# Reordering two places of TensorE's loop in a fused attention and mixture-of-experts kernel

**Trace summary.** One profiled execution on the slowest core, in us unless ns is written; L12 is line 12 of the kernel. 1 busy time (PEld: TensorE's weight loads), 2 busy tenths in 40 slices (PEclk: granted clock), 3 DMA queues, 4 the chain that ended last, 5 costly groups with the idle time before them and its releaser, 6 DMA issues.

```text
span 856.8 us, 16713 instructions
## 1 busy us (share of the span) xinstructions
PE 814.5 (95%) x5089; PEld 688.6 (80%) x5090; DVE 491.4 (57%) x1592; ACT 439.3 (51%) x1031; POOL 431.4 (50%) x588
## 2 busy tenths in 40 slices
PE   7879999999999999998999898999999999999995
PEld 4668888888888888887888776888788888888884
DVE  5698787888778888688886751143623141421120
ACT  5665566665566665555655534264736353523221
POOL 6766885777858777586863604040534030310000
PEclk9989999999999999999999998999999999999998
DMA  9522233322233222322114656172856271111110
GB/s 335 194 88 63 76 98 100 112 76 76 76 109 101 100 76 75 94 91 72 53 38 162 233 194 236 37 228 63 282 172 189 72 241 37 26 49 37 43 37 22
DMA packets 38256, 95.64 MB, mean 112 GB/s; under 512 B 4909, under 2 KB 6957, under 8 KB 38192
## 3 DMA queue, kind: packets, MB, share of 16 engines
q1 hardware_dynamic: 30000, 74.88, 26.3%
q0 software_dynamic: 4160, 12.61, 3.9%
q10 hardware_dynamic: 4032, 7.37, 2.9%
HBM read 80.14 MB, written 15.76 MB: 112 GB/s over the span
## 4 chain that ended last, share of the span: by engine, by line
PE 79%; DVE 6%; ACT 4%; issue 4%; POOL 2%; SPq 2%; DMA 2%; ACTq 1%; DVEq 0%; POOLq 0%
PE XB L1597 15%; PE HB L1568 15%; PE HB L1748 14%; PE bank L1771 11%; PE bank L1777 5%; PE bank L1506 3%; PE bank L1757 3%; PE bank L1530 2%; PE bank L1528 2%; PE bank L1494 2%; PE bank L1495 2%; PE HB L1614 2%; DVE LTl L1119 1%; ACT WH L824 1%; PE bank L1730 1%
## 5 line engine op out<-in xcount | busy, mean ns | idle before, releaser
L637 POOL DMA_INDIRECT out<-yr,ids x28 | 28.3, 1009 | 214.7 <-issue 209.7
L719 ACT ACTIVATE prob<-prob,nmax 128x260 f32<-128x260 f32 (+1 forms) x192 | 93.3, 489 | 71.4 <-DVE nmax L1040 71.4
L1377 DVE TENSOR_TENSOR hTl<-bank,hTh 128x512 fp32r<-128x512 f32 x54 | 36.7, 688 | 138.3 <-ACT hTh L941 136.1
L527 POOL TENSOR_SCALAR prob<-prob,rinv 128x132 f32<-128x132 f32 (+1 forms) x192 | 73.7, 395 | 33.5 <-DVE rinv L1057 23.2
L523 POOL TENSOR_TENSOR prob<-prob 128x256 f32<-128x256 f32 x80 | 59.6, 745 | 61.0 <-ACT prob L719 60.6
L627 POOL TENSOR_TENSOR WL<-est,WH 128x1024 fp32r<-128x1024 f32 x24 | 58.4, 2456 | 62.5 <-ACT WH L824 62.4
L1212 DVE TENSOR_TENSOR WL<-est,WH 128x1024 fp32r<-128x1024 f32 x40 | 50.1, 1286 | 46.0 <-ACT WH L824 45.8
L947 ACT ACTIVATE yr<-bank,gates 128x512 f32 (+1 forms) x28 | 19.3, 688 | 106.6 <-PE bank L1777 101.0
L1040 DVE CUSTOM_DVE_ANT_0 prob<-bank,mask 128x260 f32<-128x260 f32 (+1 forms) x192 | 70.1, 401 | 5.7 <-POOL iota8i L501 3.3
L935 ACT ACTIVATE hbuf<-HB 128x512 f32<-128x512 f32 x54 | 32.1, 596 | 78.9 <-PE HB L1748 78.8
L824 ACT CAST WH<-est 128x1024 fp32r<-128x1024 f32 x64 | 63.3, 1045 | 15.2 <-issue 11.8
(11 more groups left out here) (206 smaller groups left out, 2049.3 us busy)
## 6 DMA issues: line engine op xcount, KB each, us to landing
est<-w SPq DMA_DIRECT2D x64, 512.0 KB, 4.9
kraw<-kT SPq DMA_DIRECT2D x24, 528.0 KB, 3.6
qraw<-qT SPq DMA_DIRECT2D x24, 512.0 KB, 4.6
xs<-routed ACTq DMA_DIRECT2D x28, 257.0 KB, 2.8
vt<-v SPq DMA_DIRECT2D x24, 256.0 KB, 2.6
routed<-padrow SPq DMA_DIRECT2D x8, 257.0 KB, 3.0
wst<-w_in SPq DMA_DIRECT2D x4, 512.0 KB, 7.3
parked<-w_outT SPq DMA_DIRECT2D x4, 512.0 KB, 9.3
```

The lines of the kernel that those rows point to most:

```text
L527: pool.tensor_scalar(prob[:, h, divided(a)], prob[:, h, divided(a)], rinv[:, h:h + 1], 1.0, ALU.mult, ALU.mult).then_inc(normed, 1)
L719: act.activation(prob[:, h, scored(a)], prob[:, h, scored(a)], ACT.Exp, bias=nmax[:, h:h + 1], scale=-1.0, accum_out=esum[:, h, 0:1]).then ...
```

**Timings so far.**

- median of three: 858.41 us
- the profiled execution, its own time: 858.53 us
- its span in the profile: 856.8 us
- granted TensorE clock, mean: 0.986
- TensorE matmul busy: 814.5 us, 95%
- VectorE, ScalarE, GpSimd busy: 57%, 51%, 50%
- TensorE in the chain that ended last: 79%

**Computes.**

```python
def _attn_ref(q, k, v, n_sink, window):          # 4 batches, 8 heads, 768 positions, head size 64
    scores = scale * np.matmul(q, k.transpose(0, 1, 3, 2))
    keep = is_sink | in_window
    scores = np.where(keep, scores, -1000000000.0)
    scores = scores - np.max(scores, axis=-1, keepdims=True)
    a = np.exp(scores)
    a = a / (np.sum(a, axis=-1, keepdims=True) + 1e-09)
    return np.matmul(a, v).astype(np.float32)

def _moe_ref(x, w_in, w_out, g_ln):               # 512 -> 1024 -> 512
    h = x @ w_in
    e = np.exp(h - np.max(h, axis=-1, keepdims=True))
    solu = h * (e / (np.sum(e, axis=-1, keepdims=True) + 1e-09))
    mu = np.mean(solu, axis=-1, keepdims=True)
    var = np.mean((solu - mu) ** 2, axis=-1, keepdims=True)
    ln = (solu - mu) / np.sqrt(var + 1e-06) * g_ln
    return (ln @ w_out).astype(np.float32)
```

**Change tried.** In the loop, the scores of the last pair of heads come ahead of the transposes of the first four heads' probabilities, and the first four SoLU transposes come between the third and the last pair's value products. The work is the same, and the other engines' programs are not changed.

```diff
@@ iteration(t, att, moe, x2, row, i) of TensorE @@
                 if row:
                     rank(t - 2)
                 if att:
+                    qk(a, 3, par, i)
                     flip(a, 0)
-                    qk(a, 3, par, i)
                 if x2:
                     m2(t - 1, 0, 36)
                 if att:
...
                 if att:
                     flip_sinks(a)
-                    for p in range(HP):
+                    for p in range(HP - 1):
                         pv(a, p, par)
                 if moe:
                     flip_solu(t, 0)
                 if att:
+                    pv(a, HP - 1, par)
                     sinks(a)
                 if moe:
                     flip_solu(t, 1)
```

**Effect.** New time over old: 1.0049, so close to no change.

The changed kernel is slower: 861.94 us (median of six; 861.15 to 863.62) against 857.62 us before (median of six; 856.01 to 859.19), a ratio of 1.0049 with a 95% interval of 1.0035 to 1.0064. That is 4.3 us. The profiled execution took 863.62 us, the longest of the six, with a span of 861.9 us. The mean granted clock was 0.974 in it and 0.986 in the profile before, but from 90 to 460 us it was 1.00 in both, so the clock does not explain the loop's difference.

A forecast was written before the change was run, and what follows sets the result against it. TensorE, 95% busy, was taken to bound the loop; about 0.3 us saved in some 17 ordinary iterations (5 us), less 1.2 us at batch starts, gave -4 us, 854.4 us. Predicted 854.3 us, range 850.5 to 859.0.

The forecast's parts named there:

- SoLU transposes earlier start the next first layer 0.2 us sooner: Next iteration's first layer: its 0.33 us wait, released last by VectorE's lower SoLU half, shrinks by 0.2 us, 0.15 after masks.
- the scores put ahead save 0.15 us of the first transposes' wait of 0.21 us: Fourth probability transpose, waiting 0.21 us for GpSimd's normalising: last scores put ahead fill the time, saving 0.15 us.
- strongest counter-case: Every iteration: later copy of first transposes delays exponentials and second transposes by 0.4 us; about 862 us; slower given 0.11.
- 0.05 to 0.06 us of each gain are taken back by VectorE's masks: Masks limit both slits' gains: 0.15 us counted of 0.21 at first transposes, 0.15 of 0.2 at first layer.
- 0.4 us lost at each start of a batch: Three batch starts: first transposes end 0.4 us later, delaying SoLU exponentials and TensorE's 0.86 us wait; 1.2 us together.

**Why the prediction was wrong.**

The forecast was 854.3 us, 4 us faster; the kernel became 4.3 us slower. The forecast wanted to close two slits of TensorE (short idle times that recur in each iteration): one where the next tile's first layer starts, one in the first probability transposes. Both were closed. Each was paid back, one of them at a place that the forecast had no term for, and a third wait opened.

**Main cause.** The change closes 0.59 us of idle time per ordinary iteration and opens 0.86 us of other idle time. TensorE gained 0.31 us at the first layer and 0.28 us at the first transposes. It lost 0.36 us to two more passages between 64-wide and 128-wide matmuls, 0.23 us to a new wait at the second transposes, and 0.27 us (0.21 us at the median of 14 iterations) to new waits of the scores for masks. The iteration, measured between starts of `xTh` (the copy of the finished attention output, which is the input of the first layer), grew by 0.23 us at the median, from 18.43 to 18.66. Each half alone cost less: 858.27 us with only the scores ahead and 859.47 us with only the SoLU transposes moved, against 857.75 us before on the same chip.

**Step: SoLU transposes earlier start the next first layer 0.2 us sooner. Right, but half a ledger.** The start no longer waits, 0.31 us gained. The forecast took VectorE's lower half of the SoLU transposes for the last to release it, although the profile names `xTh`, and that was right: the first layer started 0.95 us after the start of `xTh` before and 0.63 us after it now. The step missed the price, and this is the term that the sum lacked: a group of 128\*128 transposes inside a run of 128\*64 value products makes two more passages between the forms, each with a slit of 0.17 us in the weight loads. The stretch with the value products grew by 0.36 us. The two old passages stood in the trace of before as slits of 0.17 us, one of them in the rows that the forecast used, with "issue" for a releaser; I left it unread. A kernel with two such passages added, and nothing else of the change, had 0.30 us more in that stretch and took 859.62 against 857.75 us. The Trainium skill, "TensorEngine Tiling (Array Packing)", Key Properties, states that changing the tiling mode drains TensorE; the trace agrees so far as it shows idle time at each such passage, and the cost here is 0.15 to 0.18 us each.

**Step: the scores put ahead save 0.15 us of the first transposes' wait of 0.21 us. Right, then given back.** The stretch lost 0.28 us. But the transposes also ended later by ScalarE's clock: ScalarE waited 0.33 us for them, where it had waited 0.12 us, and its copy, the SoLU exponentials and the last pair's exponentials all came 0.2 us later. GpSimd's last pair of normalisings began 12.65 us after `xTh` instead of 12.45, and TensorE now reached their results sooner, so the second transposes waited 0.21 us (0.23 us in the stretch). With the scores ahead alone the same wait appears, and the time does not move (858.27 us). The forecast had named this path as its strongest counter-case, at 862 us, from a delay of 0.4 us in every iteration, but its sum put nothing down for it in ordinary ones; the delay was 0.2 us, and it accounts for 0.23 us of the 0.86 us of new costs. That the time of the counter-case came true is in the main luck.

**Step: 0.05 to 0.06 us of each gain are taken back by VectorE's masks. Mis-sized: 0.2 to 0.27 us in the change.** The masks hang on `xTh` through VectorE, ScalarE and the routing's small operations. The second pair's masks started at the same time after `xTh` in both kernels (5.00 us before, 4.99 after), but the first layer, and the scores behind it, came 0.3 us sooner after `xTh`, so the scores now had to wait: 0.36 to 0.42 us, at the third pair, in each ordinary iteration.

Each half alone had not brought this wait in full, because each also made the masks come sooner. The routing's one-hot comparison stands ahead of them on VectorE, and it is held as long as an addition of GpSimd's that started before it. The comparison starts 4.35 to 4.47 us after `xTh` in all four kernels. GpSimd's addition starts 4.31 us after `xTh` before the change, 4.57 with the scores ahead alone, 4.06 with the SoLU transposes moved alone, and 4.30 with both. The comparison took 0.62, 0.23, 0.48 and 0.73 us in these, and the masks behind it started at 5.00, 4.61, 4.76 and 4.99 us. So the two halves shift the addition by 0.25 us each in opposite directions; together they put it back where it was. The collision is not new with the change: the change keeps it, while the scores ahead alone escape it and the SoLU transposes moved alone shorten it. The Trainium skill, "SBUF — State Buffer", section "SBUF: two separate sides", states that GpSimd and a VectorE instruction in a 2-port mode, or with two inputs in SBUF, share a port pair as an exclusive lock, held by whichever instruction starts first. The trace agrees, as the comparison ends with the addition where that began first and is short where it did not; that it ran in a 2-port mode is not shown by any run.

**Is the collision the cause of the whole loss? No.** When the comparison was placed behind the second pair's masks, the changed kernel took 858.00 us and the kernel before, treated the same, 854.18 us: 3.9 us less (against the 861.94 us measured first, on another occasion) and 3.4 us less. Between these two, measured side by side, the change still costs 3.8 us. Then the masks no longer hold the scores, which takes that wait off the cost; but the first transposes no longer wait in the old order either, which takes the 0.28 us off the gain. What is left is 0.35 us for the passages and 0.23 us at the second transposes, less 0.31 us at the first layer and 0.03 us elsewhere. In either setting the change costs about 0.24 us per iteration.

**Step: 0.4 us lost at each start of a batch. Over-sized.** The two iterations around it took 36.10 us instead of 36.02. The first transposes did end later there, but the last of the value products, now behind the first SoLU transposes, fell into TensorE's wait for GpSimd's SoLU output, and the wait behind it shrank from 0.86 to 0.65 us.

**What stays open.** The profiled executions differ by 4.3 us from the second `xTh` to the end of the loop. Of that, 0.67 us lie in one iteration with a long piece of routing work, and 0.5 us in the first two iterations, which together took 42.8 to 44.2 us in the seven kernels; neither was taken apart. That the lock makes the comparison long was read from start times; the comparison was moved, not freed of the port in its place.

**What to carry to other kernels.**

In a pipelined loop a slit on the busiest engine is worth closing only if the next wait behind it does not hang on the same chain: list, for each later wait, what it counts from, and move the gain forward until it meets one. Before one kind of matmul is put inside a run of another, look at whether their forms differ in width, and count the passages; two of them cost 0.36 us here, more than the 0.31 us that they were to gain. Where moving an order gains nothing, look for the small instruction that stands ahead of the chain's large ones on another engine: moving one 8-element comparison gave 3.4 us (857.62 to 854.18), which the reordering of TensorE never came near.

**What the runs showed of the hardware.**

- A passage between TensorE matmuls of form 128\*64 and of form 128\*128 leaves 0.12 to 0.17 us idle in the weight loads (0.17 us at most of them), in either direction, in float32; the profile calls its releaser "issue" or names whatever finished last. Two more passages cost 0.30 to 0.36 us of TensorE's time.
- A VectorE comparison of 128x8 elements took 0.23 us alone. When a GpSimd addition of 0.73 us had begun before it, it ended with that addition: 0.62 us at the median in the kernel before, and 0.72 us (up to 0.77) in the changed one, where the addition had begun 0.05 us before it.
- A delay ahead of a wait can be nearly free: 0.30 us of added passages lengthened a steady iteration by 0.03 us, as they ate a wait of 0.21 us behind them. Where a batch begins there was no such wait, and nearly all of it stayed (0.27 to 0.30 us).
